# Splitting the first layer's weights at slots 1 to 38 instead of 1 to 47

### What does this kernel compute?

```
scores = scale * q @ k.T                    # per head, 576x576
thresh = max(scores, axis=-1) - tau
attn   = softmax(where(scores >= thresh, scores, -1e9))
x      = concat_heads(attn @ v)             # 2304x512
h = x @ w_in;  g = relu(h)**2;               x   = g @ w_out        # layer 1
h = x @ w2_in; g = h * tanh(softplus(h));    out = g @ w2_out       # layer 2
```

### Which lines change?

The tiles are split at slots 1, 3, 6, 8, 11, ..., 36, 38 (tile f at 5f//2 + 1), and odd and even tiles alternate between `rg` and `y` to the end. The load of tile f + 2 is issued after the split of tile f for all f. ScalarE's first ReLU, which writes `rg`, waits until the last weight tile has been split.

```
-Y_ONLY = 12
...
         def on_y(f):
-            return f % 2 == 0 or f >= Y_ONLY
+            return f % 2 == 0
...
-        WEIGHTS_AT = {3 * f + 1 + (1 if f >= Y_ONLY else 0): f for f in range(FT)}
+        WEIGHTS_AT = {5 * f // 2 + 1: f for f in range(FT)}
...
             def load_weights(f):
-                before = f - 2 if f <= Y_ONLY else f - 1
-                if before >= 0:
-                    sp.wait_ge(w_in_low, before + 1)
-                    sp.wait_ge(w_out_low, before + 1)
+                if f >= 2:
+                    sp.wait_ge(w_in_low, f - 1)
+                    sp.wait_ge(w_out_low, f - 1)
...
                 if s in WEIGHTS_AT:
                     f = WEIGHTS_AT[s]
-                    if f + 2 <= Y_ONLY:
+                    if f + 2 < FT:
                         load_weights(f + 2)
-                    if Y_ONLY <= f < FT - 1:
-                        load_weights(f + 1)
...
             def rectify(i):
                 act.wait_ge(hidden_ready, i + 1)
+                if i == 0:
+                    act.wait_ge(w_out_low, FT)
                 if i >= 2:
                     act.wait_ge(g_ready, i - 1)
```

### Where does the old version spend its time?

One profiled execution on the slowest core, in us unless ns is written; L12 is line 12 of the kernel. 1 busy time (PEld: TensorE's weight loads), 2 busy tenths in 40 slices (PEclk: granted clock), 3 DMA queues, 4 the chain that ended last, 5 costly groups with the idle time before them and its releaser, 6 DMA issues.

```text
span 1131.4 us, 20959 instructions
## 1 busy us (share of the span) xinstructions
PE 1104.0 (98%) x7472; PEld 1025.0 (91%) x7472; DVE 765.0 (68%) x1975; ACT 634.2 (56%) x1214; POOL 578.6 (51%) x643
## 2 busy tenths in 40 slices
PE   6998999999999999999999999999999999999998
PEld 4666899999999999999999999988999998999897
DVE  6777777677677677776711014688787877878775
ACT  5676665656566566656533235655555555555554
POOL 4667887776777687668544446312222222222222
PEclk9999999999999999999999999999999999999999
DMA  5443322222212121122010204410101001010000
GB/s 150 133 133 92 98 64 66 60 69 61 60 51 78 42 75 54 50 68 56 18 48 15 89 7 137 129 56 1 57 1 56 1 1 57 1 56 1 29 1 28
DMA packets 72968, 63.62 MB, mean 56 GB/s; under 512 B 26016, under 2 KB 59296, under 8 KB 72864
## 3 DMA queue, kind: packets, MB, share of 16 engines
q1 hardware_dynamic: 67952, 57.27, 17.9%
q10 hardware_dynamic: 4912, 5.01, 1.3%
HBM read 48.10 MB, written 13.63 MB: 55 GB/s over the span
## 4 chain that ended last, share of the span: by engine, by line
PE 86%; DVE 5%; ACT 4%; issue 2%; DMA 1%; POOL 0%; SPq 0%; POOLq 0%; ACTq 0%; DVEq 0%
PE acc L131 8%; PE acc L132 8%; PE acc L133 8%; PE hidden L131 7%; PE hidden L133 7%; PE hidden L132 7%; PE pT L982 6%; PE outs L1011 3%; PE outs L1012 3%; PE scores L133 3%; PE scores L131 3%; PE scores L132 3%; PE pT L133 3%; PE pT L131 3%; PE pT L132 3%; PE scores L971 2%
## 5 line engine op out<-in xcount | busy, mean ns | idle before, releaser
L564 POOL TENSOR_TENSOR g_lo<-g,g_hi 128x384 fp32r<-128x384 f32 x96 | 98.0, 1020 | 305.6 <-ACT g_hi L601 305.6
L538 POOL TENSOR_SCALAR probs<-probs,inv_sum,flat 128x576 f32<-128x576 f32 x144 | 122.1, 848 | 116.9 <-DVE inv_sum L820 116.6
L131 PE MATMUL hidden<-x_hi,w_hi 128*128 128x256 f32 x576 | 171.3, 297 | 5.5 <-ACT rg L674 3.6
L131 PE MATMUL acc<-g_hi,w_hi 128*128 128x256 f32 x576 | 163.8, 284 | 0.0
L132 PE MATMUL acc<-g_lo,w_hi 128*128 128x256 f32 x576 | 162.9, 283 | 0.0
L133 PE MATMUL acc<-g_hi,w_lo 128*128 128x256 f32 x576 | 162.7, 283 | 0.0
L133 PE MATMUL hidden<-x_hi,w_lo 128*128 128x256 f32 x576 | 162.6, 282 | 0.0
L132 PE MATMUL hidden<-x_lo,w_hi 128*128 128x256 f32 x576 | 162.4, 282 | 0.0
L784 DVE TENSOR_SCALAR_CACHE_REDUCE s_neg<-scores 128x576 f32<-128x576 f32 x126 | 95.1, 755 | 86.8 <-PE scores L972 79.4
L554 POOL TENSOR_TENSOR rg<-rg 128x256 f32<-128x256 f32 x144 | 105.4, 732 | 77.7 <-ACT rg L674 76.9
L559 POOL TENSOR_TENSOR g_lo<-rg,g_hi 128x256 fp32r<-128x256 f32 x144 | 113.8, 790 | 11.3
(11 more groups left out here) (118 smaller groups left out, 3021.4 us busy)
## 6 DMA issues: line engine op xcount, KB each, us to landing
k_raw<-kT SPq DMA_DIRECT2D x48, 144.0 KB, 2.9
q_raw<-qT SPq DMA_DIRECT2D x48, 144.0 KB, 3.0
y<-w_in SPq DMA_DIRECT2D x26, 256.0 KB, 2.8
y<-w_out SPq DMA_DIRECT2D x26, 256.0 KB, 3.1
x<-y ACTq DMA_DIRECT2D x9, 512.0 KB, 2.9
x_raw<-x SPq DMA_DIRECT2D x6, 768.0 KB, 5.1
out<-y SPq DMA_DIRECT2D x18, 256.0 KB, 2.4
v_raw<-v SPq DMA_DIRECT2D x32, 128.0 KB, 2.6
```

Of the source, the lines that this page charges most:

```text
L131: pe.matmul(out, a_hi, b_hi, start=first, stop=False, **flags)
L538: pool.tensor_scalar(probs[:, t, :], probs[:, t, :], inv_sum[:, t:t + 1], flat[:, t:t + 1], ALU.mult, ALU.add).then_inc(probs_ready, 1)
L564: pool.tensor_tensor(g2_lo[:, k % GRING, :], g2[:, k % 2, :], g2_hi[:, k % GRING, :].bitcast(F32), ALU.subtract).then_inc(g2_split, 1)
```

### How fast was the old version?

| | us |
|---|---|
| time, median of 3 | 1133.21 (1133.11 to 1134.44) |
| the profiled execution | 1133.19 |
| its span | 1131.4 |
| TensorE (PE) busy | 1104.0 (98%) |
| weight load (PEld) busy | 1025.0 (91%) |
| VectorE (DVE) busy | 765.0 (68%) |
| ScalarE (ACT) busy | 634.2 (56%) |
| GpSimd (POOL) busy | 578.6 (51%) |

### What was expected?

The prediction took TensorE to bound the kernel, so only its gaps could change. Its terms, 1.0 + 0.2 - 0.6 = 0.6 us faster, gave 1132.6 us, between 1130.9 and 1134.2 us.

### Did it help?

About level: a run takes 0.16% more time than it did.

The kernel after takes 1136.03 us (median of 17 runs, 1133.25 to 1137.62) against 1133.41 us of the kernel before (median of 17); the ratio is 1.0016, 95% interval 1.0009 to 1.0022. That is slower by 1 to 2.5 us, under 0.2% in the middle of the interval, and above the predicted range. The profiled execution took 1137.38 us, with a span of 1135.6 us.

What follows compares the result with a forecast made beforehand.

Steps and rivals of the forecast that it cites:

- the price of the added splits: Three more splits ahead of slot 40, each one ScalarE copy and two GpSimd subtractions: about 0.6 us lost in all.
- the copy at slot 41 costs about 1 us: At slot 41 ScalarE's 1.05 us copy precedes the ReLU the next product waits for; removing it wins 1.0 us.
- the 0.2 us counted for the splits at slots 44 and 47: In block 0, removing these two splits saves GpSimd work; TensorE has only some 0.3 us idle there, so 0.2 us won.
- each of three more copies ahead of slot 40 shows for about 0.2 us: About a third of each added 1.05 us ScalarE copy shows on TensorE: three times 0.2 us, about 0.6 us lost.
- GpSimd's part costs nothing: Added subtractions ahead of slot 40: GpSimd is busy 46.45 of 73 us, its product used two slots later; nothing counted.
- the change can win or lose only the length of TensorE's gaps: TensorE's gaps limit any effect: about 1.5 us in block 0, about 7 us in the two stretches before.
- the new wait of the first ReLU costs nothing: The split at slot 38 stays and ends before the first product does, so the ReLU's wait costs nothing.
- The way named for the other side: Slower by over 0.2%: copies delay awaited attention transposes at most of sixteen splits, 0.25 us each, about 1136 us; chance 0.08.

### Why was the prediction wrong?

The main cause of the slowdown: two of the new split places open a gap of about 1 us each in TensorE's work at slots 34 and 40, and in most executions TensorE's clock falls to half behind them. In the profiled execution, one of the slowest, the two stretches at half clock cost 2.4 us: 1.64 us were lost around slot 34, where the same gap at a full clock cost 0.16, and 1.12 us around slot 40, where it cost 0.16. The gap at slot 40 itself cost 0.80 us (0.16 against 0.64 won without it). Over all runs the clock's share is smaller: the 13 with a fallen clock took 1136.06 us in the median, the 4 without 1134.93, against 1133.41 of the kernel before. Four runs that spread over 2 us give only a rough division of the 2.6 us between the gaps and the clock. With two tiles moved by one slot each, and all else of the change kept, both gaps were gone, no run had a fallen clock, and the kernel took 1132.55 us against 1132.81 (ratio 0.9997, 0.9988 to 1.0007, where the change has 1.0009 to 1.0022).

The steps that failed are the price of the added splits, taken from the average idle time of ScalarE and GpSimd in place of what stands behind each split, and the clock, which was taken as full without a word.

- **That the copy at slot 41 costs about 1 us, and taking it away wins that: right.** TensorE's wait there went from 1.20 to 0.24 us and the slots behind it came 0.94 us earlier. At slot 44 0.33 us of that were given back, and the 0.2 us counted for the splits at slots 44 and 47 did not show: about 0.6 us won in place of 1.2.
- **That each of three more copies ahead of slot 40 shows for about 0.2 us: wrong, because it was an average.** ScalarE's 20.8 us of waiting were shared out evenly over 31 copies. (The 0.2 us don't follow from that either: a third of 1.05 us is 0.35 us, and three times that would have left the forecast 0.15 us faster in place of 0.6.) But a copy costs by the place where it stands. Of the splits from slot 6 to 31 only the one at slot 6 is followed by a loss that can be seen (0.31 us; no run moved it). The first slots vary: from slot 0 to 8 the profiled executions of the four kernels with the new rhythm lost 0.5, 0.7, 2.0 and 0.6 us, and what part of that belongs to the earlier split at slot 3 was not tested. The one at slot 33 stood with its 1.05 us in front of the tile that TensorE was about to weigh, and TensorE waited for nearly all of it (1.12 us against 0.17). With that split alone moved back by one slot the wait was 0.17 us again.
- **That GpSimd's part costs nothing, because its product is used later: wrong.** The weights were in time; the order was what cost. The split at slot 36 filled GpSimd's pause of 2.15 us, so its next split came late and lay over VectorE's last subtraction for x. That took 1.40 us in place of 0.61 and held the first product. With the split of slot 36 one slot earlier it took 0.60 us and the product waited 0.22 us.
- **That the change can win or lose only the length of TensorE's gaps: wrong twice.** At slot 34 a gap costs less at a full clock: 0.95 us late at once, 0.17 us two slots on, with the kernel before and one tile moved to slot 33. With the clock at half it costs more, and the forecast had no term for the clock at all. Nothing in the rows of the kernel before pointed to a fall: its clock is full throughout, behind waits of 1.13 and 1.20 us too.
- **That the new wait of the first ReLU costs nothing: right.** The last split ended at 118.2 us and the ReLU began at 120.9 us, behind its product.
- **The way named for the other side**, a cost at most of the sixteen splits through the new rhythm, gave about the right time (1136 us) for the wrong reason: the splits at slots 33 and 36 cost, and the clock behind them, not most of the sixteen. That the number came near is luck.

The clock's part is shown by rows in one execution of the kernel after, and by counts in the others: a mean clock of 0.998 or less in 13 of 17 runs with both gaps, 10 of 33 with one gap (three kernels), none of 44 with neither (the kernel before and the one with both tiles moved). A gap of 1 us alone is not enough: the kernel before has single waits of 1.13 us (before the product at 110.09 us) and 1.20 us (at 123.98 us), and none of its 33 runs has a fallen clock. The two gaps that were followed by a fall each stand close behind another wait, of 0.67 and 0.69 us, which was there before the change; whether that is the condition, no run tests. Why one execution falls behind a gap and another does not, these runs don't show either. The Trainium skill, "TensorE: Matmul & The Clock Gate", Part 1, says that the gate goes by how busy the array was in windows that run on by themselves, so that the same kernel differs from run to run; the counts here, which differ between runs of one kernel, agree with the last part.

### What carries over to other kernels?

Where a background task is spread over slots, price each place by what stands behind it in that engine's order (here ScalarE at slot 33, GpSimd at slot 36), not by the engine's average idle time. On a TensorE that is busy for nearly the whole span, look at what the clock does behind a new gap of about 1 us, and look whether another wait stands close before it. Here one gap was caught up but for 0.17 us at full clock, while 1.64 us stayed where the clock fell behind it. If a change with a sound gain comes out slower, move single places by one slot and read the gaps in each trace: the times of single moves were too close to tell them apart, the gaps were not.

### What did the runs show of the hardware?

In one profiled execution TensorE's clock went to half less than 1 us behind a wait of 1.12 us, and again behind one of 1.02 us, each time for about 3 us. The clock had been full since 24 us at least before the first fall, and for only some 16 us before the second (1.00 from 103 to 119 us). By the mean clock of the runs, 13 of 17 fell with two such gaps, 10 of 33 with one, and none of 44 with waits of 0.2 us in the same places. The length of the wait is not all: behind single waits of 1.13 and 1.20 us elsewhere no run of the kernel before fell, and in the execution with the two falls the clock stayed full behind another wait of 1.13 us (before 112.09 us).

VectorE's subtraction with both inputs in SBUF did not run beside GpSimd's. In the kernel after it ended at 118.47 us, 0.29 us after GpSimd's half tile (116.92 + 1.26 = 118.18), and in the kernel before at 115.68 us, again 0.29 us after GpSimd's (115.39), although it had begun at quite another point of it: 1.40 us long in one, 0.61 us in the other. With no GpSimd instruction at the same time it took 0.41 us, as here in the kernel before:

```profile
192.65 0.41 DVE L845 TENSOR_TENSOR x_lo<-x_raw,x_hi 128x256 fp32r<-128x256 f32 x1
```

The Trainium skill, "SBUF — State Buffer", section "Who interferes with whom", says that a VectorE instruction with two SBUF inputs contends with a GpSimd instruction that reads SBUF and that the later one fully waits; the trace agrees, with these numbers.
